# Centroid logits placed among the transposes of five attention steps, with key and query loads issued half a turn of the pair loop earlier

## The edit

The keys' logits are taken from step 0 of the pair before and go into steps 9, 10 and 11 of the pair before that, two tiles a step, between the transposes. The queries' logits stay one pair ahead and go among the transposes of steps 0 and 1, three tiles a step. The load of raw keys and queries is moved from the start of `pair_loads` to the end of the turn before, behind the mask copies of head 0 and ahead of one copy of `pvs`. The last turn of the loop is written out.

```diff
-        def steps(emit, tail=lambda t: None, opening=1):
+        def steps(emit, tail=lambda t: None, opening=1, closing=1):
...
-                with eng.Fori(opening, NP - 1) as it:
+                with eng.Fori(opening, NP - closing) as it:
...
+        def two_more(m):
+
+            return not isinstance(m, int) or m + 2 < NP
...
                 first = isinstance(m, int) and m == 0
-                if nxt and not first:
-                    load_raw(m + 1)
                 if not first:
...
                 if nxt:
                     low_rows_copy(m + 1, 0)
                     mask_copy(m + 1, 0)
+                    if two_more(m):
+                        load_raw(m + 2)
                 pv_copy(m, 0, 0)
...
-            def logits(m, which):
+            def logits(m, which, tiles=range(QT)):
...
-                wait_raw(pe, m, which)
-                if which == 0:
+                if tiles[0] == 0:
+                    wait_raw(pe, m, which)
+                if which == 0 and tiles[0] == 0:
...
-                for t in range(QT):
+                for t in tiles:
...
-                last.then_inc(logits_done, 1)
+                if tiles[-1] == QT - 1:
+                    last.then_inc(logits_done, 1)
...
+                    beside = {}
+                    if nxt and two_more(pair) and s in (9, 10, 11):
+                        beside = {3 + i: (pair + 2, 0, (2 * (s - 9) + i,)) for i in range(2)}
+                    if nxt and s in (0, 1) and not second(pair + 1):
+                        beside = {2 + i: (pair + 1, 1, (3 * s + i,)) for i in range(3)}
                     pe.wait_ge(exp_done, g1 + 1)
                     for a in range(2):
                         at_least(pe, pt_lo, 2 * g1 + a - 1)
                         for k in range(3):
+                            if 3 * a + k in beside:
+                                logits(*beside[3 * a + k])
                             last = pe.transpose(ps[:, 4 + a, k * P:(k + 1) * P],
...
-                if nxt and s in (0, 1) and not second(pair + 1):
-                    logits(pair + 1, s)
...
-            steps(emit, first_hidden)(pe)
+            steps(emit, first_hidden, closing=2)(pe)
```

More of the change, by code:

```diff
@@ L285, in run @@
                         emit(pair, s, True, True)
-                with eng.Fori(opening, NP - 1) as it:
+                with eng.Fori(opening, NP - closing) as it:
                     for s in range(2 * QT):
                         emit(it, s, True, True)
-                for s in range(2 * QT):
-                    emit(NP - 1, s, True, False)
+                for pair in range(NP - closing, NP):
+                    for s in range(2 * QT):
+                        emit(pair, s, True, pair < NP - 1)
                 for t in range(QT):
@@ L545, in _ @@
             pair_loads(1, True)
-            with sp.Fori(2, NP - 1) as m:
+            with sp.Fori(2, NP - 2) as m:
                 pair_loads(m, True)
+            pair_loads(NP - 2, True)
             pair_loads(NP - 1, False)
```

## The program it belongs to

```python
c_n = centroids / (np.linalg.norm(centroids, axis=-1, keepdims=True) + 1e-06)
q_assign = np.argmax(np.einsum('bhsd,hcd->bhsc', q_n, c_n), axis=-1)
k_assign = np.argmax(np.einsum('bhsd,hcd->bhsc', k_n, c_n), axis=-1)
mask = q_assign[:, :, :, None] == k_assign[:, :, None, :]
scores = scale * np.matmul(q, k.transpose(0, 1, 3, 2))
scores = np.where(mask, scores, -1000000000.0)
scores = scores - np.max(scores, axis=-1, keepdims=True)
attn = np.exp(scores)
attn = attn / (np.sum(attn, axis=-1, keepdims=True) + 1e-09)
return np.matmul(attn, v)
```

## Where the time went without the edit

| what | value |
|---|---|
| median of three runs | 1514.04 us |
| profiled execution, its own time | 1513.41 us |
| span of its trace | 1511.6 us |
| TensorE busy | 1506.4 us (100%) |
| VectorE busy | 1033.8 us (68%) |
| ScalarE busy | 559.4 us (37%) |
| GpSimd busy | 572.2 us (38%) |
| granted TensorE clock | 1.0 |

### Profiler output for the unedited kernel

How to read it: one execution, slowest core, us unless ns; L and a number is a source line. 1 busy time by engine, 2 the same in 40 slices (tenths; PEclk the granted TensorE clock), 3 DMA queues, 4 the chain that set the end, 5 groups by cost and what they waited for, 6 DMA issues and landing times.

```text
span 1511.6 us, 23542 instructions
## 1 busy us (share of the span) xinstructions
PE 1506.4 (100%) x7834; PEld 1350.5 (89%) x7834; DVE 1033.8 (68%) x1730; ACT 559.4 (37%) x1115; POOL 572.2 (38%) x415
## 2 busy tenths in 40 slices
PE   9999999999999999999999999999999999999999
PEld 8999998888888898899898999989889998989898
DVE  8888888999889554565656565655655565555655
ACT  7888898778676311111111111111111111111111
POOL 5466652100002249844324344262442433434310
PEclk9999999999999999999999999999999999999999
DMA  6777764000001001011011010110101101101002
GB/s 156 196 179 196 196 165 151 0 1 1 1 15 42 29 14 43 15 56 43 15 42 43 28 43 14 42 56 14 42 14 42 42 28 42 38 18 56 14 15 84
DMA packets 77296, 84.28 MB, mean 56 GB/s; under 512 B 7296, under 2 KB 55712, under 8 KB 77216
## 3 DMA queue, kind: packets, MB, share of 16 engines
q1 hardware_dynamic: 77216, 83.33, 20.0%
HBM read 54.65 MB, written 3.19 MB: 38 GB/s over the span
## 4 chain that ended last, share of the span: by engine, by line
PE 99%; DVE 1%; ACT 0%; POOL 0%; issue 0%; POOLq 0%; DVEq 0%; ACTq 0%
PE ps L952 12%; PE ps L953 12%; PE ps L951 11%; PE ps L793 9%; PE ps L791 9%; PE ps L792 9%; PE ps L691 4%; PE ps L707 4%; PE ps L830 3%; PE ps L831 3%; PE ps L739 3%; PE ps L738 3%; PE ps L832 3%; PE ps L740 3%; PE ps L673 2%; PE ps L674 2%
## 5 line engine op out<-in xcount | busy, mean ns | idle before, releaser
L1571 DVE SCALAR_TENSOR_TENSOR acc<-ps,gate,acc 128x512 f32<-128x512 f32 x371 | 278.1, 750 | 186.1 <-PE ps L953 186.1
L953 PE MATMUL ps<-w2h,hl 128*128 128x512 f32 x742 | 289.7, 390 | 0.0
L952 PE MATMUL ps<-w2l,hh 128*128 128x512 f32 x742 | 289.6, 390 | 0.0
L951 PE MATMUL ps<-w2h,hh 128*128 128x512 f32 x742 | 288.6, 389 | 0.0
L1171 ACT ACTIVATE hh<-ps 128x384 fp32r<-128x384 f32 x256 | 119.6, 491 | 339.5 <-PE ps L793 216.3
L1224 ACT ACTIVATE p1s<-ps 128x384 f32<-128x384 f32 x58 | 28.6, 492 | 472.1 <-PE ps L793 472.1
L1527 DVE SCALAR_TENSOR_TENSOR hl<-ps,hh 128x384 fp32r<-128x384 f32 x256 | 141.3, 553 | 87.9 <-ACT hh L1171 81.6
L953 PEld LDWEIGHTS ps<-w2h,hl 128*128 128x128 f32 x742 | 139.3, 188 | 29.1
L952 PEld LDWEIGHTS ps<-w2l,hh 128*128 128x128 f32 x742 | 139.2, 188 | 28.0
L951 PEld LDWEIGHTS ps<-w2h,hh 128*128 128x128 f32 x742 | 139.3, 188 | 27.7
L1781 POOL TENSOR_SCALAR w1h<-raw 128x1792 fp32r<-128x1792 f32 x28 | 47.7, 1702 | 287.0 <-PE ps L793 286.6
(11 more groups left out here) (210 smaller groups left out, 3146.9 us busy)
## 6 DMA issues: line engine op xcount, KB each, us to landing
raw<-in_w SPq DMA_DIRECT2D x64, 256.0 KB, 3.3
raw<-in_w SPq DMA_DIRECT2D x32, 512.0 KB, 3.4
K<-KH SPq DMA_DIRECT2D x30, 192.0 KB, 2.9
Q<-QH SPq DMA_DIRECT2D x30, 192.0 KB, 3.6
win_raw<-in_w_in SPq DMA_DIRECT2D x16, 256.0 KB, 4.2
Kraw<-in_kT SPq DMA_DIRECT2D x8, 384.0 KB, 3.2
Qraw<-in_qT SPq DMA_DIRECT2D x8, 384.0 KB, 4.1
vraw<-in_v SPq DMA_DIRECT2D x8, 384.0 KB, 4.4
```

The costliest lines, as they stand in the source:

```text
L951: pe.matmul(o, lh, w2hi[:, fh, :], start=(fh == 0), stop=False)
L952: pe.matmul(o, lh, w2lo[:, fh, :], start=False, stop=False)
L953: last = pe.matmul(o, ll, w2hi[:, fh, :], start=False, stop=(fh == 1))
L1571: dve.scalar_tensor_tensor(out=acc[:, tt, :], in0=y, scalar=g, in1=acc[:, tt, :], op0=ALU.mult, op1=ALU.add).then_inc(y_added, 1)
```

## A guess before measuring

TensorE was taken to set the pace, busy throughout. Six waits of 3.4 us (20 us) plus the smaller spreading loss gave 20 to 23 us, taken as 21: 1535 us, between 1521 and 1541.

## On the chip

The edit cost 2.1% of the run time.

The changed kernel takes 1546.44 us (median, 1545.13 to 1547.03) against 1514.04 us before: 32.4 us more, a ratio of 1.0212 with a 95% interval of [1.0201, 1.0223]. The prediction was 1535 us, 1521 to 1541; the direction was right and the size too small, by 11.4 us.

The account below looks back on a forecast made before the run.

Parts of the forecast that it names:

- The wait in step 9: TensorE stands about 3.4 us in step 9 for keys landing at 153.3 us, in pairs 0 to 5: 20 us.
- A wait was priced at its own length: Each TensorE wait for keys in step 9 counted as 3.4 us, six times 20 us, with no term for the clock.
- the spreading: Logits run in pieces among transposes: less catch-up time for VectorE and ScalarE before ranking, small waits gained; 0 to 0.5 us lost per pair.
- The moved load: In the queue, the load takes the pvs copy's place at 150.30 us instead of 152.14 us, 1.8 us earlier; no disturbance priced.
- The way to the other side: Queue reaches the load 3 us sooner as copies go faster; no wait left, 1510 us; faster by over 0.2% given 0.07.

## Review

### Why the size was wrong, and the direction right

The forecast was 1535 us, 21 us more than before; the changed kernel took 1546.44 us, 32.4 us more. The kernel works through pairs of heads, each in twelve steps, 0 to 11. The main cause: the first key logits were moved 8 us earlier, to step 9, and the load that they need only 2 us, so TensorE stands idle for about 3.4 us in each of six pairs, and its clock falls to half in each. With key logits made from a resident tile in place of the loaded keys (the cluster assignment of these keys is left out), everything else unchanged, the kernel took 1514.54 us instead of 1546.44 us: 31.9 of the 32.4 us hang on that one wait.

- **The wait in step 9 was forecast at 3.4 us, six times, 20 us.** It was right, and for the reason given: the load was issued 0.7 us after step 9 had begun and landed 3.0 us later, both as read from the trace of before. Measured: six waits, 20.5 us of idle time in the trace, and 21.4 us by the runs, as the kernel with the waits filled by matmuls (1535.92 us) less the one without the need for the load (1514.54 us). The logits of one pair start 3.91 us after the first transpose of step 9 and would start 0.33 us after it: 3.6 us.
- **A wait was priced at its own length. This is the step that failed.** The forecast put what TensorE's clock does behind a wait at nothing, without a reason. In the changed kernel the granted clock drops from 1.00 to 0.66 and 0.50 in the 4 us behind the wait, and product matmuls start 0.32 us apart instead of 0.18 us. In one pair step 9 takes 111.66 - 104.20 = 7.46 us against 2.42 us without the wait, 5.04 us more, of which 3.6 us are the wait; with the 0.2 us by which step 10 is longer (2.63 against 2.42 us), the slow clock costs about 1.6 to 1.7 us in this pair, 10 us in six. The direct measurement agrees: with 18 matmuls run in each wait, so that the clock stays at 1.0, the kernel took 1535.92 us, 10.5 us less, although it does more work. Wait, clock and the spreading (below) give 21.4 + 10.5 + 0.8 = 32.7 us against the kernel before as measured beside these runs (1513.71 us); the change cost 32.4 us against its first measurement (1514.04 us). The Trainium skill (TensorE: Matmul & The Clock Gate, section "HAM oscillation — how this bites in real kernels") describes this pattern, a wait for a DMA in every turn of a loop after which TensorE starts each turn at the low clock; by that rule such a wait costs more than its length, and the trace agrees, at 1.6 to 1.7 us behind the wait worked out here.
- **The spreading itself was forecast to lose 0 to 0.5 us a pair.** The bound holds: a pair takes 28.96 us without the wait for keys, against 159.33 - 130.49 = 28.84 us before. But two effects nearly cancel, and the forecast had nothing for the second, so that the sum came out is partly luck. VectorE has less time before it ranks the logits, and the transposes of step 3 wait 0.51 us for the low parts that it makes behind the ranking; a loss of this kind was forecast. Against this, two tiles of logits between transposes cost 0.35 us and three 0.52 us, together 2.1 us a pair, where the two blocks of six cost 2.5 us. The total is 0.8 us in the kernel, inside its uncertainty (ratio 1.0007, [0.9997, 1.0017]), so there was nothing to win that could have paid for a wait.
- **The moved load was taken as harmless in itself.** So it is: with only the load moved and all logits at their old places, the kernel took 1514.1 us (ratio 1.0001).
- **The way to the other side was a load that comes 3 us sooner.** Without the wait the time would have been 1514.5 us, not 1510 us. And issuing sooner is not enough: with the load put ahead of the mask copies, it was issued 3.5 us sooner against step 9 and took 6.4 us instead of 3.0 us to land, while the DMA engines were at a share of 1.0, and the kernel took 1539.72 us. No run tried the new places two steps later, from step 11 on; as an estimate, the load would be in time there, since the wait is 3.4 us and steps 9 and 10 take 2.1 us each without logits.

### What to carry to other kernels

When work is moved to an earlier place, compare how far it moves with how far the load that it needs moves, both in microseconds of the profile: here 8 against 2. Price a wait of TensorE by its length plus the slow stretch behind it, which here added half of it again (10.5 us to 21.4 us). And ask whether the DMA engines are free where a load is put; here an issue 3.5 us earlier, into a full stretch, landed hardly earlier.

### What the runs showed of the hardware that was not expected

- TensorE's clock was granted at 0.50 of full speed for some 3 to 4 us behind each idle stretch of 3.24 to 3.92 us (in the opening pair, from 37 us to nearly 44 us around a wait of 3.16 us that ended at 38.28 us); 18 matmuls of 128x384 put in the same gap kept it at 1.00. Behind a wait of 2.07 us, in the kernel with the load ahead of the mask copies, it stayed at 1.00.
- The same load of 384 KB landed in 3.0 us or in 6.4 us, the latter where it was issued 3.5 us earlier, between the copies of the low parts and the mask copies, with the DMA engines at a share of 1.0; that their backlog is the reason was argued, not isolated.
- A tile of centroid logits (two matmul records of 32 columns each) costs 0.21 us in a block of its own (1.26 / 6) and 0.17 us between transposes (0.52 / 3).
